# The h stage of a gated layer: when PSUM tiles are moved out, and which engine forms three of the eight low parts

### What is the reference?

```python
def _moe2_ref(x, w_in, conv_w, w_out) -> np.ndarray:
    # x (4, 768, 320), w_in (320, 1024), conv_w (3, 1024), w_out (1024, 320)
    h = np.maximum(x @ w_in, 0.0)
    pad = K // 2
    hp = np.concatenate([np.zeros((B, pad, D_ff)), h, np.zeros((B, pad, D_ff))], axis=1)
    conv_out = np.zeros_like(h)
    for k in range(K):
        conv_out += conv_w[k][None, None, :] * hp[:, k:k + S, :]
    gate = 1.0 / (1.0 + np.exp(-conv_out))
    return (h * gate @ w_out).astype(np.float32)
```

### What does the change do?

`take_h` of tiles 0 to 4 stands where it stood; that of tile 5 moves from loop step f = 3 to f = 4, tile 6 from step 4 to 5 and tile 7 from step 5 to 6, and in its step it now comes behind the high part and not ahead of it. The low parts of h tiles 2, 4 and 6 are formed by GpSimd, at the end of its list for each batch, and counted on a semaphore of their own; those of 0, 1, 3, 5 and 7 stay on VectorE.

```diff
+        h_lo_pool = sem("h_lo_pool")
...
+        BY_POOL = [2, 4, 6]
+        BY_DVE = [f for f in range(F2) if f not in BY_POOL]
+
+        def wait_low(eng, b, f):
+
+            if f in BY_POOL:
+                eng.wait_ge(h_lo_pool, b * len(BY_POOL) + BY_POOL.index(f) + 1)
+            else:
+                eng.wait_ge(h_lo, b * len(BY_DVE) + BY_DVE.index(f) + 1)
...
-                    sp.wait_ge(h_lo, b * F2 + F2 - 2)
+                    wait_low(sp, b, F2 - 3)
...
-                    pe.wait_ge(h_lo, b * F2 + j + 1)
+                    wait_low(pe, b, j)
...
+                AHEAD = LAG
                 take_h(0)
                 for f in range(F2 + 1):
                     if f < F2:
                         wait_taken(act, b, ("h", f))
                         if f >= 3:
-                            act.wait_ge(h_lo, b * F2 + f - 2)
+                            wait_low(act, b, f - 3)
                         act.activation(cv[:, f % 3], hp[f % 3][:, 0:S], ACT.Copy, scale=taps[:, 0, f:f + 1]).then_inc(h_tap, 1)
                     if f == 0:
                         take_h(1)
-                    if f + 2 < F2:
+                    if f + 2 <= AHEAD:
                         take_h(f + 2)
                     if f >= 1:
                         act.wait_ge(h_mul, b * F2 + f)
                         act.activation(hg[:, 0, f - 1, :], cv[:, (f - 1) % 3], ACT.Copy).then_inc(h_hi, 1)
-                    if f == F2 - 1 and b + 1 < B:
+                    if AHEAD <= f < F2 - 1:
+                        take_h(f + 1)
+                    elif f == F2 - 1 and b + 1 < B:
                         take_x(b + 1, 0)
...
-                    if f >= 1:
+                    if f >= 1 and f - 1 in BY_DVE:
                         dve.wait_ge(h_hi, b * F2 + f)
                         low(hg[:, 1, f - 1, :], cv[:, (f - 1) % 3], hg[:, 0, f - 1, :], h_lo)
...
+                for f in BY_POOL:
+                    pool.wait_ge(h_hi, b * F2 + f + 1)
+                    low(hg[:, 1, f, :], cv[:, f % 3], hg[:, 0, f, :], h_lo_pool)
```

### Where does the old version spend its time?

How to read it: one execution, slowest core, us unless ns; L and a number is a source line. 1 busy time by engine, 2 the same in 40 slices (tenths; PEclk the granted TensorE clock), 3 DMA queues, 4 the chain that set the end, 5 groups by cost and what they waited for, 6 DMA issues and landing times.

```text
span 878.2 us, 29938 instructions
## 1 busy us (share of the span) xinstructions
PE 785.6 (89%) x13477; PEld 725.6 (83%) x13477; DVE 508.1 (58%) x706; ACT 386.4 (44%) x521; POOL 291.8 (33%) x476
## 2 busy tenths in 40 slices
PE   4785997899898997787789999999999999999997
PEld 3775886788787886676679999899989999899996
DVE  5695564575665764323248468634786247753485
ACT  1222333334334344343356266721767127661374
POOL 4078895790880883820003100112002120030200
PEclk9788889899999999889999999999999999999999
DMA  9996973965875555443151010100101001010001
GB/s 113 140 141 108 121 117 70 130 97 122 101 98 122 86 132 109 127 96 58 56 152 41 1 37 15 49 1 1 37 19 46 1 0 38 20 45 0 1 1 45
DMA packets 238203, 59.10 MB, mean 67 GB/s; under 512 B 228448, under 2 KB 233468, under 8 KB 238076
## 3 DMA queue, kind: packets, MB, share of 16 engines
q1 hardware_dynamic: 160092, 43.75, 25.8%
q10 hardware_dynamic: 77984, 13.45, 11.2%
HBM read 43.01 MB, written 14.16 MB: 65 GB/s over the span
## 4 chain that ended last, share of the span: by engine, by line
PE 63%; POOL 14%; issue 6%; DVE 6%; DMA 5%; ACT 3%; SPq 2%; ACTq 1%; DVEq 0%; POOLq 0%
PE p L1045 37%; PE p L690 9%; POOL prod L456 4%; POOL t_pair L459 4%; PE p L848 3%; POOL prod L439 3%; POOL y_t L442 3%; PE p L1137 3%; PE p L788 2%; PE p L798 2%; DVE stage L1340 2%; PE p L833 2%; PE p L814 2%; PE p L711 1%; PE p L755 1%
## 5 line engine op out<-in xcount | busy, mean ns | idle before, releaser
L1354 POOL TENSOR_TENSOR big<-stage,big 128x1024 fp32r<-128x1024 f32 x12 | 28.8, 2399 | 275.9 <-DVE stage L1294 275.9
L456 POOL TENSOR_TENSOR prod<-t_pair 128x30 f32<-128x30 f32 (+9 forms) x150 | 91.6, 611 | 83.9 <-DMA t_pair<-m_scratch 72.4
L1045 PE MATMUL p<-xs,w 128*128 128x384 f32 x560 | 110.1, 335 | 0.0
L1045 PE MATMUL p<-wsg_hi,big 128*128 128x384 f32 x384 | 98.5, 335 | 1.4 <-ACT stage L1199 1.1
L1045 PEld LDWEIGHTS p<-xs,w 128*128 128x128 f32 x560 | 98.5, 188 | 0.3
L1045 PE MATMUL p<-wo,big 128*128 128x320 f32 x576 | 91.4, 312 | 7.0 <-DVE big L1258 7.0
L1045 PEld LDWEIGHTS p<-wo,big 128*128 128x128 f32 x576 | 85.3, 188 | 12.3 <-DVE big L1258 11.1
L459 POOL TENSOR_TENSOR t_pair<-t_pair,prod 128x30 f32<-128x30 f32 (+9 forms) x150 | 91.0, 607 | 11.8
L1045 PEld LDWEIGHTS p<-wsg_hi,big 128*128 128x128 f32 x384 | 69.6, 188 | 2.4 <-ACT stage L1199 1.7
L616 DVE TENSOR_TENSOR ar_sb<-p,mask 128x512 f32<-128x512 f32 x24 | 16.6, 690 | 70.2 <-PE p L788 70.2
L1340 DVE SCALAR_TENSOR_TENSOR stage<-tmp,cols,stage 128x768 f32<-128x768 f32 x48 | 48.8, 1016 | 12.9 <-ACT stage L1232 12.0
(11 more groups left out here) (154 smaller groups left out, 1681.0 us busy)
## 6 DMA issues: line engine op xcount, KB each, us to landing
raw_r<-in_r_dram SPq DMA_DIRECT2D x48, 80.0 KB, 3.6
vp<-in_v_dram ACTq DMA_DIRECT2D x96, 40.0 KB, 2.3
x_scratch<-y_t ACTq DMA_DIRECT2D x48, 80.0 KB
out_dram<-stage SPq DMA_DIRECT2D x11, 320.0 KB, 2.3
m_scratch<-n_t SPq DMA_DIRECT2D x48, 64.0 KB
t_pair<-m_scratch SPq DMA_DIRECT2D x5, 512.0 KB, 4.5
t_scratch<-t_pair SPq DMA_DIRECT2D x5, 512.0 KB, 4.3
t_sb<-t_scratch SPq DMA_DIRECT2D x20, 128.0 KB, 2.7
```

What stands on the lines that cost most here:

```text
L456: pool.tensor_tensor(p_v, tp[:, 0:s, s:s + 1].to_broadcast([PAIRS, s, n]), tp[:, s:s + 1, s + 1:C].to_broadcast([PAIRS, s, n]), ALU.mult). ...
L1045: last = pe.matmul(out_of(p, half), l, r, start=step == 0 and first, stop=step == steps - 1 and not part)
L1354: pool.tensor_tensor(dst, src, hi.bitcast(F32), ALU.subtract).then_inc(sem_, 1)
```

### What were the times without the change?

| what | value |
|---|---|
| time, median of 2 runs | 883.68 us (883.38 to 883.97) |
| the profiled execution's own time | 879.97 us |
| its span | 878.2 us |
| TensorE matmul, busy | 785.6 us (89%) |
| TensorE weight load, busy | 725.6 us (83%) |
| VectorE, busy | 508.1 us (58%) |
| ScalarE, busy | 386.4 us (44%) |
| GpSimd, busy | 291.8 us (33%) |
| chain that ended last: TensorE | 63% |
| chain that ended last: VectorE / ScalarE | 6% / 3% |
| granted TensorE clock, mean | 0.957 |

### What did the forecast say?

The prediction took TensorE plus its waits to set the end of the h stage: 883.7 - 11.1 (waits for low parts) + 8.0 (stalls for tile 5's move) = 880.6 us. It predicted 880.8 us, range 877 to 885.5.

### What happened to the run time?

The kernel now needs 1.3% more time.

The changed kernel takes 891.32 us (median of 11 runs), the kernel before 879.88 us in the runs beside it (median of 10): ratio 1.0128, 95% interval 1.0105 to 1.0151. It is slower by 11.4 us. The 883.7 us of the prediction's sum were the median of the first two of these runs of the kernel before. The profiled execution of the changed kernel took 891.47 us, its span is 889.7 us (before: 878.2 us).

A forecast was written before the change was run, and what follows sets the result against it.

The forecast's parts named there:

- the prediction's sum: Whole kernel: 883.7 us before, minus 11.1 us of waits for low parts, plus 8.0 us of stalls, gives 880.6 us.
- The waits for low parts, 11.1 us, go away: Last y groups of the h stage: they should find their low parts ready, about 11 us saved over four batches.
- the two reasons that the prediction gave: h stage: VectorE loses three 0.96 us low parts per batch; ScalarE's high part no longer stands behind a waiting move.
- The later move of tile 5 makes TensorE wait 2.0 us per batch: Load for h tile 6: the move, behind tile 3's high part, ends about 852.2, needed at 850.18; 8 us in all.
- The forecast for this part, about 3 us saved: Later moves without GpSimd low parts: ratio 0.997 if the clock stays full, 1.005 if it falls.
- The pass of 1.85 us on GpSimd has some us until its reader comes: Low parts on GpSimd: each lasts about 1.85 us, but has some us to spare, so last y groups find them ready.
- its strongest way to the slower side: Ahead of tile 5's move: overlapping GpSimd and VectorE passes slow each other, some 1.5 us more; stall 14 us, time 886.6.
- The theory formed after the result: h stage, before the experiments: GpSimd's passes cost only through a late tile 5 move; with old moves, ratio 0.990 to 1.000.

### Why was the prediction wrong?

The prediction was 880.8 us (877 to 885.5), which is 2.9 us less than the 883.7 us it started from; the kernel became slower by 11.4 us (ratio 1.0128). Main cause: **in the changed order, GpSimd's pass for the low part of tile 2 holds up VectorE's second tap of tile 3 for as long as it runs, and the move of tile 5, now behind that chain, comes too late for TensorE**: that tap took 2.66 us in place of 1.02, and TensorE waited 3.8 us per batch where it had not waited before. With that one low part back on VectorE, and all else of the change kept, the ratio was 0.9970 (0.9943 to 0.9997) in place of 1.0128.

- *The waits for low parts, 11.1 us, go away.* Right in size: in the changed kernel the y groups wait for none. But of the two reasons that the prediction gave, fewer low parts on VectorE and moves that no longer hold up ScalarE, the first is not borne out. With the moves changed and all eight low parts on VectorE these waits went away too (there TensorE also comes 2.16 us later to the last y groups); with the three low parts on GpSimd and the moves as before they grew from 11.1 to 21.1 us.
- *The later move of tile 5 makes TensorE wait 2.0 us per batch.* Right for what it was worked out for, moves changed and taps at 1.02 us: with the moves changed and all low parts left on VectorE, TensorE waited 2.16 us per batch, 8.6 in all, and the ratio was 0.9994 (0.9964 to 1.0024); a batch became 0.6 us shorter. The forecast for this part, about 3 us saved, is within that interval.
- *The pass of 1.85 us on GpSimd has some us until its reader comes, and the taps ahead of the move of tile 5 stay at 1.02 us each.* This is the step that failed. The pass did take 1.85 us and its reader did have time, but the tap beside it did not stay at 1.02 us: it took 2.66 us. TensorE's wait for tile 5 became 3.8 us per batch, 15.2 us in all, in place of the 8 us of the sum. The prediction named this as its strongest way to the slower side, with a wait of 3.5 us per batch, but left it out of its sum. Its figure for that way, 886.6 us or 2.9 us slower, was still too low, mainly because of the next point.
- *The clock was left out of the sum.* In all four batches the granted clock went to 0.50 (1.2 GHz) for some us: in two of them during the wait of 3.8 us, in the other two a little over 1 us after it. From h tile 6 to h tile 7 TensorE took 7.74, 6.96, 7.76 and 6.98 us in place of 5.43, which is 7.7 us in all. This share is read from the trace; no run kept the long wait and the full clock at once. With waits of about 2 us the clock fell in some batches only: in one of four with the moves changed and all low parts on VectorE, in one of four with the low part of tile 2 back on VectorE, in two of four with the move of tile 5 back.
- The terms with their measured sizes: + 15.2 + 7.7 - 11.1 = + 11.8 us, against a difference of 11.5 us between the two profiled spans.

The Trainium skill, page "SBUF — State Buffer", section "Who interferes with whom", says that a VectorE instruction with two inputs in SBUF and a GpSimd instruction that reads SBUF exclude each other, and that the second to start waits until the first is through. The traces agree: the tap that started with GpSimd's pass (856.72 us) ended 0.81 us after that pass did. The same section says that a VectorE instruction with one SBUF input is not held, outside some faster modes; in the changed kernel's trace two statistics passes, which have one input, started 0.14 us into a 2.40 us pass of GpSimd and took 1.29 us together, as they should at their mean of 0.685 us each:

```profile
568.01 1.29 DVE L1294 BATCH_NORM_STATS2 st<-stage 128x6 f32<-128x512 f32 x2 [0.22 <-ACT stage L1202]
```

The Trainium skill, page "TensorE: Matmul & The Clock Gate", section "What's actually happening", has TensorE's clock halved by a gate that watches how busy the engine has been. The rows agree in the changed kernel's last batch: 1.00 before the wait, 0.50 a little over 1 us after it, and 1.00 again about 3 us later.

The theory formed after the result was too narrow in one point. It held that GpSimd's passes cost only together with the late move. With the moves as they were before the change and the three low parts on GpSimd the ratio was 1.0128 (1.0077 to 1.0180), all the same. There the loss takes another way: no wait for a move, the clock full, but the last four y groups wait 5.3 us per batch for their low parts in place of 2.8. Multiplies took 1.98 and 1.95 us in place of 0.96, a pair of taps 3.69 in place of 2.07, and two of the waits end with GpSimd's own pass, 1.83 us in place of 0.95. With the moves changed and nothing on GpSimd it was 0.9994. So the passes on GpSimd are the cause in either order, and the order decides where they hurt. Which of the three costs how much in the old order was not measured. In the changed order the high part follows its multiply at once, so that GpSimd starts just as the second tap of the next tile does. What lies behind the move of tile 5 is then covered: with tiles 4 and 6 on GpSimd their held taps cost 0.2 us of a batch of 105.8 us.

Left open: whether, with the moves changed, tiles 4 and 6 on GpSimd gain anything over all eight on VectorE. The ratios, 0.9970 and 0.9994, have intervals that overlap, and the time of one batch, 105.83 against 105.62 us, says the opposite.

### What carries over to other kernels?

Before a two-input pass goes from VectorE to GpSimd, look at what VectorE does in the time when it will run: what had two inputs in SBUF there was stretched by the rest of GpSimd's pass (1.02 to 2.66 us here), and only off the critical path is that free. When a change makes TensorE wait, look at the granted clock behind the wait too: here each wait of 3.8 us came with another 1.5 to 2.3 us at the lower clock. And try each part of a change alone: here the later moves were neutral, and, with them in place, one of the three tiles of the other part made the whole loss.

### What did the runs show of the hardware that had not been expected?

- A tap or a multiply of VectorE (two inputs in SBUF) made almost no headway during a subtraction of GpSimd on SBUF: 1.02 us became 2.66, and 0.96 became 1.98. GpSimd's pass itself stayed at 1.82 to 1.86 us.
- TensorE's clock fell behind waits as short as 2.0 to 2.2 us in some batches (4 of 12 over the three kernels that had them), and with waits of 3.8 us in 4 of 4. In two batches of the changed kernel it fell during the wait already (0.55 from 533.0 to 534.8 us, 0.77 from 750 to 753 us). With the old order of moves and the three low parts on GpSimd, where no wait of the h stage was longer than 1.9 us, it stayed at 1.00 in all four batches.
